# Attention scores by four stacked products a chunk in place of six, with the parts summed by VectorE

**Trace summary.** One profiled execution on the slowest core, in us unless ns is written; L12 is line 12 of the kernel. 1 busy time (PEld: TensorE's weight loads), 2 busy tenths in 40 slices (PEclk: granted clock), 3 DMA queues, 4 the chain that ended last, 5 costly groups with the idle time before them and its releaser, 6 DMA issues.

```text
span 1325.1 us, 20954 instructions
## 1 busy us (share of the span) xinstructions
PE 1318.8 (100%) x7058; PEld 1165.3 (88%) x7058; DVE 918.9 (69%) x2111; ACT 768.6 (58%) x1867; POOL 311.1 (23%) x274
## 2 busy tenths in 40 slices
PE   9999999999999999999999999999999999999999
PEld 8989989999998999999899999988888888888887
DVE  5877879688787968878796887877649762322232
ACT  5986757576675757667575766745538652222222
POOL 5532223121222212122221212211111111111111
PEclk9999999999999999999999999999999999999999
DMA  7531313031130303112130311243729641111110
GB/s 295 175 108 41 100 29 100 22 107 37 40 100 29 100 22 106 37 42 99 29 100 23 106 37 43 74 139 76 255 62 330 237 140 47 47 40 40 47 39 28
DMA packets 61580, 116.81 MB, mean 88 GB/s; under 512 B 11849, under 2 KB 20297, under 8 KB 61361
## 3 DMA queue, kind: packets, MB, share of 16 engines
q1 hardware_dynamic: 44496, 81.11, 18.7%
q10 hardware_dynamic: 10880, 20.97, 4.5%
q0 software_dynamic: 6112, 13.56, 3.3%
HBM read 91.28 MB, written 27.08 MB: 89 GB/s over the span
## 4 chain that ended last, share of the span: by engine, by line
PE 95%; DVE 2%; DMA 1%; ACT 1%; SPq 1%; issue 0%; DVEq 0%
PE h_ps L730 29%; PE y_ps L745 29%; PE h_ps L842 13%; PE y_ps L856 13%; PE av_ps L711 3%; PE s_ps L695 3%; DMA table<-rows_t_hi 1%; PE t_ps L702 1%; PE t_ps L828 1%; PE s_ps L850 1%; PE av_ps L850 1%; DVE weights_lo L1228 0%; DVE g_lo L1243 0%; ACT soft L980 0%; SPq L406 0%
## 5 line engine op out<-in xcount | busy, mean ns | idle before, releaser
L1264 DVE CUSTOM_DVE_ANT_0 products<-scratch,wide 128x512 f32<-128x512 f32 x297 | 287.4, 968 | 8.1 <-DVE logits L1264 0.5
L730 PE MATMUL h_ps<-rows_t_hi,weights_lo 128*128 128x384 f32 (+1 forms) x772 | 260.9, 338 | 0.0
L730 PE MATMUL h_ps<-rows_t_hi,weights_hi 128*128 128x384 f32 (+1 forms) x772 | 260.0, 337 | 0.0
L1032 ACT ACTIVATE scratch<-h_ps 128x384 f32<-128x384 f32 x192 | 94.6, 492 | 284.8 <-PE h_ps L730 281.2
L730 PE MATMUL h_ps<-rows_t_lo,weights_hi 128*128 128x384 f32 (+1 forms) x772 | 258.8, 335 | 0.0
L745 PE MATMUL y_ps<-weights_hi,g_lo 128*128 128x512 f32 x576 | 228.0, 396 | 0.9 <-DVE g_lo L1243 0.8
L745 PE MATMUL y_ps<-weights_lo,g_hi 128*128 128x512 f32 x576 | 226.4, 393 | 0.0
L745 PE MATMUL y_ps<-weights_hi,g_hi 128*128 128x512 f32 x576 | 225.9, 392 | 0.0
L1243 DVE TENSOR_TENSOR g_lo<-scratch,g_hi 128x384 fp32r<-128x384 f32 x192 | 119.9, 625 | 84.7 <-ACT g_hi L963 82.3
L551 POOL TENSOR_TENSOR qk_lo<-qk_raw,qk_hi 128x768 fp32r<-128x768 f32 x66 | 124.8, 1891 | 135.4 <-ACT qk_hi L963 135.4
L730 PEld LDWEIGHTS h_ps<-rows_t_hi,weights_lo 128*128 128x128 f32 x772 | 145.1, 188 | 12.0 <-DVE rows_t_lo L1197 4.5
(11 more groups left out here) (184 smaller groups left out, 2402.6 us busy)
## 6 DMA issues: line engine op xcount, KB each, us to landing
qk_raw<-in_qk SPq DMA_DIRECT2D x66, 384.0 KB, 3.0
expert_raw<-in_w ACTq DMA_DIRECT2D x25, 512.0 KB, 6.1
expert_raw<-in_w SPq DMA_DIRECT2D x21, 512.0 KB, 5.6
out<-scratch SPq DMA_DIRECT2D x12, 768.0 KB
x_rows<-scratch SPq DMA_DIRECT2D x12, 768.0 KB
v_raw<-in_v SPq DMA_DIRECT2D x66, 128.0 KB, 2.1
scratch<-in_w ACTq DMA_DIRECT2D x15, 512.0 KB
wide<-in_w_out SPq DMA_DIRECT2D x7, 512.0 KB, 5.1
```

The source lines that it names most:

```text
L730: mm = pe.matmul(h_ps[f % 2][:, begin:end], w[:, f // PAIR, kt, fs], x[:, z, kt, begin:end], start=kt == 0 and n == 0, stop=kt == KT - 1 a ...
L1032: act.activation(r_buf[f % 2], h_ps[f % 2][:, 0:TOK], ACT.Relu).then_inc(r_done, 1)
L1264: dve.tensor_tensor_reduce(products[:, :], x2_sb[:, t, :], gate_w[:, e, :], 1.0, 0.0, ALU.mult, ALU.add, logits[:, t, e:e + 1]).then_inc(d ...
```

**Timings so far.**

- time, median of three runs: 1327.66 us
- span of the profiled execution: 1325.1 us
- PE busy, share: 1318.8 us, 100%
- DVE busy, share: 918.9 us, 69%
- ACT busy, share: 768.6 us, 58%
- POOL busy, share: 311.1 us, 23%
- chain that ended last: PE 95%, of it score products (L695) 3%, value products (L711) 3%
- ACT exponentials (L980): x528, 120.6 us, mean 303 ns
- DVE dot products (L1264): x297, 287.4 us, mean 968 ns
- POOL rest of q and k (L551): x66, 124.8 us, mean 1891 ns
- ACT relu (L1032), square (L1036), g_hi (L963), v_hi (L963), mean: 492, 520, 527, 419 ns
- DVE scalar-tensor-tensor for x2 (L1253), 128x512, mean, 300 to 380 us: 748 ns
- moved by DMA: 116.81 MB

**Reference program.**

```python
def _attn_ref(q, k, v):                      # (8, 8, 576, 64), chunks of 64
    scores = scale * np.matmul(q_c, k_c.transpose(0, 1, 2, 4, 3))
    scores = scores - np.max(scores, axis=-1, keepdims=True)
    attn = np.exp(scores)
    attn = attn / (np.sum(attn, axis=-1, keepdims=True) + 1e-09)
    out = np.matmul(attn, v_c)

def _moe_ref(x, w_in, w_out, s, b):          # 4608 x 512, 512 x 2048, 2048 x 512
    h = x @ w_in
    r = np.maximum(h, 0.0)
    g = s * (r * r) + b
    return (g @ w_out)

def _moe2_ref(x, w_skip, w_gate, w1, w2):    # eight experts, 512 x 1024 and 1024 x 512
    do_compute = x @ w_skip > 0
    logits = xc @ w_gate
    e_idx = np.argmax(logits, axis=1)        # each kept token goes to one expert
    ...
        h = np.maximum(xc[mask] @ w1[e], 0.0)
        y[mask] = gate_w[mask, None] * (h @ w2[e])
    out[do_compute] = xc + y
```

**Modification.** q comes in 64 rows for four pairs of heads, twice, once on each half of the partitions; so does k. A copy with a scale of one on the lower half of the partitions and zero on the upper keeps the high part of q on the lower half and nothing on the upper; the subtraction that follows leaves the low part below and, above, the whole of q rounded to fp32r. k is split in the usual way on both halves. One product of `q_stack` by the two parts of k side by side gives 256 columns for one pair of heads: four a chunk instead of six, over two PSUM banks (`s_ps` and `av_ps` as one tile). ScalarE copies one part of the scores to SBUF, VectorE adds the other and takes the maximum, and the exponentials read SBUF over 128 partitions. The order of the stages on ScalarE and VectorE changes, new waits guard the shared banks, and one buffer for relu and square takes the place of two. The dot products become scalar-tensor-tensor instructions. An input buffer is added for the experts.

```diff
-            qk_raw = att("qk_raw", [P, SLOTS, 6 * P], F32)
+            qk_raw = att("qk_raw", [P, SLOTS, 8 * P], F32)
             v_raw = att("v_raw", [P, 4 * D], F32)
-            qk_top = att("qk_hi", [P, 6 * P], F32R)
-            qk_rest = att("qk_lo", [P, 6 * P], F32R)
+            qk_split_sb = att("qk_hi_lo", [P, 12 * P], F32R)
+            s_rest = att("scores_lo", [P, 4, CHUNK], F32)
...
-        q_hi, q_lo = (a[:, 0:2 * P].rearrange("p (J n) -> p J n", J=2) for a in (qk_top, qk_rest))
-        k_hi, k_lo = (a[:, 2 * P:6 * P].rearrange("p (J n) -> p J n", J=2) for a in (qk_top, qk_rest))
+        q_stack, k_hi, k_rest = (qk_split_sb[:, n * 4 * P:(n + 1) * 4 * P] for n in range(3))
+        k_both = qk_split_sb[:, 4 * P:12 * P].rearrange("p (l n) -> p l n", l=2)
...
-        s_blocks = s_ps[:, :].rearrange("p (j x t) -> p j x t", j=4, x=2)
+        pair_ps = pb("pair_ps", [P, 1024])
+        s_ps, av_ps = (pair_ps[:, n * 512:(n + 1) * 512] for n in range(2))
+
+        s_blocks = pair_ps[:, :].rearrange("p (j l x t) -> p j l x t", j=4, l=2, x=2)
...
-                pool.wait_ge(qk_hi, n - CPT + 1)
-                pool.tensor_tensor(qk_rest[:, :], qk_raw[:, c % SLOTS, :], qk_top[:, :].bitcast(F32),
+                pool.wait_ge(qk_hi, 2 * (n - CPT) + 1)
+                pool.tensor_tensor(q_stack, qk_raw[:, c % SLOTS, 0:4 * P], q_stack.bitcast(F32),
+                                   ALU.subtract).then_inc(qk_split, 1)
+                pool.wait_ge(qk_hi, 2 * (n - CPT) + 2)
+                pool.tensor_tensor(k_rest, qk_raw[:, c % SLOTS, 4 * P:8 * P], k_hi.bitcast(F32),
                                    ALU.subtract).then_inc(qk_split, 1)
...
             def attention(stage, n, c):
                 if stage == "B":
-                    pe.wait_ge(qk_split, n - CPT + 1)
-                    pe.wait_ge(exp_done, n)
-                    for J in range(2):
-                        for m, (qt, kt) in enumerate(((q_lo, k_hi), (q_hi, k_lo), (q_hi, k_hi))):
-                            mm = pe.matmul(s_ps[:, J * 256:(J + 1) * 256], qt[:, J, :],
-                                           kt[:, J, :], start=m == 0, stop=m == 2)
+                    pe.wait_ge(qk_split, 2 * (n - CPT + 1))
+                    pe.wait_ge(x_ready, n if c == 0 else n - 1)
+                    if not (isinstance(n, int) and n == CPT):
+                        pe.wait_ge(scores_summed, n - CPT)
+                    for j in range(4):
+                        js = slice(j * P, (j + 1) * P)
+                        mm = pe.matmul(pair_ps[:, j * 256:(j + 1) * 256], q_stack[:, js], k_both[:, :, js],
+                                       start=True, stop=True)
                     mm.then_inc(scores_done, 1)
                 if stage == "C":
                     pe.wait_ge(probs_done, n + 1)
@@ -706,6 +717,7 @@
                     pe.wait_ge(v_split, n - CPT + 1)
                     pe.wait_ge(probs_kept, n + 1)
                     pe.wait_ge(x_ready, n)
+                    pe.wait_ge(scores_summed, n - CPT + (1 if c == CPT - 1 else 2))
...
                 if stage == "A":
                     act.wait_ge(qk_in[z2], 16 * loads)
                     act.wait_ge(scores_done, n)
-                    keep(qk_top[:, :], qk_raw[:, z2, :]).then_inc(qk_hi, 1)
+                    act.activation(q_stack, qk_raw[:, z2, 0:4 * P], ACT.Identity, scale=low_half).then_inc(qk_hi, 1)
+                    keep(k_hi, qk_raw[:, z2, 4 * P:8 * P]).then_inc(qk_hi, 1)
                 if stage == "B":
+                    act.wait_ge(scores_done, n + 1)
+                    for x in range(2):
+                        xs = slice(64 * x, 64 * x + 64)
+                        last = keep(s_rest[xs, :, :], s_blocks[xs, :, 1, x, :])
+                    last.then_inc(scores_kept, 1)
+                if stage == "B2":
                     act.wait_ge(max_done, n + 1)
                     act.activation(row_bias[:, :], row_max[:, :], ACT.Copy, scale=-SCALE).then_inc(row_bias_done, 1)
                     act.wait_ge(row_bias_done, n - CPT + 1)
-                    for x in range(2):
-                        xs = slice(64 * x, 64 * x + 64)
-                        for h in range(4):
-                            last = act.activation(probs[xs, c % 2, h, :], s_blocks[xs, h, x, :], ACT.Exp,
-                                                  bias=row_bias[xs, h:h + 1], scale=SCALE)
+                    for h in range(4):
+                        last = act.activation(probs[:, c % 2, h, :], probs[:, c % 2, h, :], ACT.Exp,
+                                              bias=row_bias[:, h:h + 1], scale=SCALE)
                     last.then_inc(exp_done, 1)
...
-                act.activation(r_buf[f % 2], h_ps[f % 2][:, 0:TOK], ACT.Relu).then_inc(r_done, 1)
+                act.activation(u_buf[f % 2], h_ps[f % 2][:, 0:TOK], ACT.Relu).then_inc(r_done, 1)
 
             def hi_of_g(i, f):
                 act.wait_ge(r_done, FT * i + f + 1)
-                act.activation(u_buf[f % 2], r_buf[f % 2], ACT.Square).then_inc(u_done, 1)
+                act.activation(u_buf[f % 2], u_buf[f % 2], ACT.Square).then_inc(u_done, 1)
...
-                    order = {1: "AgCDB", FT - 1: "DgCAB"}.get(f, "CgADB")
+                    order = {1: "AgCDB", FT - 1: "DgCAB"}.get(f, "CgBAD")
                     for name in order:
                         if name == "g":
                             hi_of_g(i, f)
                         for stage, c in waiting:
                             if stage == name:
                                 attention(stage, CPT * (i + 1) + c, c, 1 - z, i + 1)
+                    for stage, c in waiting:
+                        if stage == "B":
+                            attention("B2", CPT * (i + 1) + c, c, 1 - z, i + 1)
...
-                    dve.wait_ge(scores_done, n + 1)
+                    dve.wait_ge(scores_kept, n - CPT + 1)
                     for x, xs in enumerate(halves):
-                        last = dve.tensor_reduce(row_max[xs, :], s_blocks[xs, :, x, :], AX.X, ALU.max)
-                    last.then_inc(max_done, 1)
+                        last = dve.tensor_tensor(probs[xs, c % 2, :, :], s_blocks[xs, :, 0, x, :], s_rest[xs, :, :], ALU.add)
+                    last.then_inc(scores_summed, 1)
+                    dve.wait_ge(scores_summed, n - CPT + 1)
+                    dve.tensor_reduce(row_max[:, :], probs[:, c % 2, :, :], AX.X, ALU.max).then_inc(max_done, 1)
...
-                    dve.tensor_tensor_reduce(products[:, :], x2_sb[:, t, :], gate_w[:, e, :], 1.0,
-                                             0.0, ALU.mult, ALU.add, logits[:, t, e:e + 1]).then_inc(dots_done, 1)
+                    dve.scalar_tensor_tensor(products[:, :], x2_sb[:, t, :], 1.0, gate_w[:, e, :], ALU.mult, ALU.mult,
+                                             accum_out=logits[:, t, e:e + 1]).then_inc(dots_done, 1)
...
-                    order = "DCBg" if f == FT - 1 else "CBgD"
+                    order = "DCBg" if f == FT - 1 else "CgBD"
...
-        a = a.reshape(b, 2, 2, 2, chunks, 64, d)
-        return a.transpose(0, 4, 3, 6, 2, 1, 5).reshape(b * chunks, 2 * d, 4 * 64)
-
-    k = np.zeros((b * chunks, 2, d, 2, 2, 128), inputs["k"].dtype)
-    for r in range(2):
-        k[:, r, :, :, r, :] = turned(inputs["k"]).reshape(b * chunks, 2, d, 2, 128)[:, r]
+        a = a.reshape(b, 2, 4, chunks, 64, d).transpose(0, 3, 5, 2, 1, 4).reshape(b * chunks, d, 8 * 64)
+        return np.concatenate([a, a], axis=1)
```

More of the change, by code:

```diff
@@ L95, in chunked_attention_moe @@
         GL = sb("g_lo", [P, 2, TOK], F32R)
-        scratch = sb("scratch", [P, 4 * TOK + SUB * DM], F32)
+        scratch = sb("scratch", [P, 2 * TOK + SUB * DM], F32)
         products = sb("products", [P, DM], F32)
@@ L107, in chunked_attention_moe @@
         row_bias = sb("row_bias", [P, 4], F32)
-        s_col = sb("s_col", [P, 1], F32)
-        b_col = sb("b_col", [P, 1], F32)
+        columns = sb("columns", [P, 3], F32)
+        s_col, b_col, low_half = (columns[:, n:n + 1] for n in range(3))
         logits = sb("logits", [P, SUB, E + 1], F32)
@@ L154, in chunked_attention_moe @@
             soft = att("soft", [P, 2, 4, CHUNK], F32)
-        expert_raw = sb("expert_raw", [P, 5 * STAGE], F32)
-        idx, next_held, held, sent = (sb(name, [P, 2], I32) for name in ("idx", "next_held", "held", "sent"))
+        expert_raw = sb("expert_raw", [P, 6 * STAGE], F32)
+        records_held = sb("records_held", [P, 8], I32)
+        idx, next_held, held, sent = (records_held[:, 2 * n:2 * n + 2] for n in range(4))
         blank = TH[:, KT * TOK:KT * TOK + 2 * ROWS // P].bitcast(I32)
-        q_hi, q_lo = (a[:, 0:2 * P].rearrange("p (J n) -> p J n", J=2) for a in (qk_top, qk_rest))
-        k_hi, k_lo = (a[:, 2 * P:6 * P].rearrange("p (J n) -> p J n", J=2) for a in (qk_top, qk_rest))
+        q_stack, k_hi, k_rest = (qk_split_sb[:, n * 4 * P:(n + 1) * 4 * P] for n in range(3))
```

(38 more changed lines are left out.)

**Predicted.** TensorE was taken to bound the kernel in the eleven stretches carrying attention; 15 us saved on score products, less 3 us of new waits, gave 1316 us, range 1310 to 1331 us.

**Effect.** About level: a run takes 0.41% more time than it did.

The changed kernel took 1332.78 us (median of four runs, 1331.66 to 1335.09) against 1327.71 us for the kernel before (median of four): a ratio of 1.0041, 95% interval 1.0029 to 1.0053, so slower by about 0.4%. The forecast was 1316 us with a range of 1310 to 1331 us.

The account below looks back on a forecast made before the run.

Parts of the forecast that it names:

- What bounds the kernel, and what four products save: Eleven stretches carrying next-tile attention: TensorE sets the pace; four score products of six per chunk save 15 us.
- some chunks lose a little, 3 us in all: TensorE's value products and scores, now sharing both banks: waits in some chunks cost 3 us in all.
- one margin, 0.4 us: End of h to the value product: other engines' work counted at 4.4 us, product due at 4.8 us.
- ScalarE about even: ScalarE per chunk: two 0.37 us copies and 0.4 us of wider split added, four of eight 303 ns exponentials lost.
- over 70 us of VectorE: 297 dot products on VectorE: 985 ns each against 748 ns as scalar-tensor-tensor, giving back over 70 us.
- The way to the other side: GpSimd slows VectorE, dots gain nothing, each chunk waits 0.5 us: 33 us lost, 15 won, 1346 us; slower 0.19.

**Why the prediction was wrong.**

The main cause of the 1332.78 us: in each of ten tiles TensorE waited 1.33 us ahead of the last value product, for a VectorE subtraction queued behind the routing. With the routing moved behind that subtraction and nothing else the changed kernel took 1317.95 us. The second part is the first tile, 4.44 us longer: with GpSimd's long additions there cut to one column it took 78.94 us instead of 83.14 us.

**What bounds the kernel, and what four products save: right.** The forecast took 0.115 us for a score product of 256 columns and so 15 us off TensorE. A score step went from 0.95 to 0.71 us, 0.24 us for each of 66 chunks, 15.8 us. With the waits of the later tiles gone, a tile took 75.72 us against 77.20 us before the change.

**The failed step: "some chunks lose a little, 3 us in all".** The forecast put the waits at 3 us; they took some 19 us, 13.3 us in the ten later tiles and 5.9 us in the first one (an estimate: the 4.44 us by which it grew and the 1.48 us that its products should have saved). That is more than the 15.8 us gained.

*The last value product of each tile, the main cause.* In ten tiles TensorE stood still for 1.33 us on average, 13 us in all, against 14 to 15 us that the products save there; the ten tiles together took 771.42 us after 771.99 us. It waited for VectorE's subtraction for the last chunk's turned probabilities, which stood behind eight routing instructions. Moving those behind the subtraction took the changed kernel from 1332.8 to 1317.95 us and the ten tiles to 757.2 us, and gave the kernel before nothing (1327.15 us).

The forecast worked out one margin, 0.4 us, from the end of h through ScalarE's and VectorE's work to the ordinary value product, and took it for all. For the ordinary step it was right, and no wait showed there. In the changed kernel VectorE's sum ended 0.43 us ahead of the product:

```profile
321.62 0.86 DVE L1201 TENSOR_TENSOR soft<-pair_ps,scores_lo 64x256 f32<-64x256 f32 x2 [0.20 <-ACT scores_lo L975]
...
322.91 0.28 PE L723 MATMUL pair_ps<-probs_t_hi,v_lo 128*128 128x256 f32 x1
```

But the last value product is issued inside the h products, after three of twelve, some 1.5 us earlier in its step than the others, and VectorE has the routing just ahead of it. There was 0.4 us to spare there before the change. Against it stand 0.95 us by which ScalarE's step got longer, 0.43 us for a routing instruction that GpSimd now held up (0.61 us instead of 0.18), and 0.26 us by which TensorE arrives earlier, since its own steps are shorter. With 0.1 us from the end of the subtraction to the start of the product that adds up to the measured 1.33 us.

*"ScalarE about even": wrong, and it was the source.* The forecast added busy times, and one of them was mis-sized: it priced the exponentials at their recorded 303 ns, so four fewer of eight would save 1.2 us a chunk. But eight of them took 1.84 us from start to end, 0.23 us apart, and four over all partitions take 1.07 us: 0.77 us saved. ScalarE's busy time rose from 768.6 to 803.4 us, 0.5 us a chunk. For the wait even that is not the measure. What counts is when the step ends: the scores now go from ScalarE (copy, 0.77 us) to VectorE (sums and maximum, 1.3 us) and back, and in the step of the last chunk, with no q and k left to split, ScalarE idles for 1.38 us of that. Before, it idled 0.40 us there. The saving on the exponentials is spent on the copy, and what stands in order behind it (relu, square, the copy of the value product, then VectorE's rest, dots and routing) is 0.95 us later. With one exponential in place of four, 0.56 us less for ScalarE, the wait fell from 1.33 to 0.91 us and the kernel to 1326.84 us: so ScalarE's length is passed on. That the hand-over to VectorE made it longer is read from the rows. No run took it out by itself, and none undid the new order of the stages on the two engines, which is part of the same change.

*The first tile: 4.44 us, not in the sum at all.* There GpSimd also adds up the weights for the bias. GpSimd and VectorE in the changed kernel, just ahead of the scores of a chunk, and these scores:

```profile
59.97 2.69 POOL L593 TENSOR_TENSOR bias<-bias,scratch 128x512 f32<-128x512 f32 x2
60.30 0.42 DVE L1207 TENSOR_REDUCE row_sum<-soft 128x4 f32<-128x256 f32 x1 [1.37 <-ACT soft L997]
60.76 0.56 DVE L1209 TENSOR_SCALAR row_sum_eps<-row_sum 128x4 f32<-128x4 f32 x1
...
61.56 1.37 DVE L1214 TENSOR_TENSOR soft<-soft,row_inv 128x256 f32<-128x256 f32 x1
62.86 1.21 DVE L1250 TENSOR_TENSOR weights_lo<-scratch,weights_hi 128x1024 fp32r<-128x1024 f32 x1
...
64.57 0.86 DVE L1219 TENSOR_TENSOR rows_t_lo<-pair_ps,rows_t_hi 64x256 fp32r<-64x256 f32 x2
...
65.53 0.71 PE L706 MATMUL pair_ps<-qk_hi_lo 128*128 128x256 f32 x4 [0.63 <-issue]
```

The scores (L706) start at 65.53 us, 0.1 us after the rows are done, although TensorE was through with the turning products at 64.9 us: the wait is the one that came with the shared banks, since before the scores did not have to wait for these rows. The rows are late because the multiplication takes 1.37 us, where it takes 0.42 us elsewhere, while GpSimd's additions run. With those additions cut to one column the first tile took 78.94 us instead of 83.14 us (78.70 us before). Taking the rows ahead of g and of the turned probabilities in that tile did not help (1333.71 us). GpSimd's additions were there before the change, and the multiplication took 1.38 us in five chunks then too; but TensorE was busy 78.54 of the 78.70 us, so they cost nothing that shows. The new wait made TensorE feel them. Without the long additions the four waits at the scores still came to 1.6 us, about what the products save in the tile.

**The dot products: wrong in size and in reason, and without effect.** The forecast let the other form give back over 70 us of VectorE. It gave 48 us (287.4 to 239.6 us), none of it by the form: put into the kernel before by itself it took 967 ns against 968 ns, and the kernel 1327.41 us. In both traces a dot product that meets no GpSimd work takes 0.69 us. 50 of 297 start while GpSimd subtracts for q and k; they take 2.3 us before and 1.2 to 1.4 us after, because the one subtraction of 768 columns, 1.85 us, is now two of 512 columns, 1.30 us each. Their mean went from 2.34 to 1.38 us, and 50 times 0.96 us is the whole gain of 48 us. Such a pair before (the POOL row, then the DVE row):

```profile
344.49 2.10 POOL L551 TENSOR_TENSOR qk_lo<-qk_raw,qk_hi 128x768 fp32r<-128x768 f32 x1 [3.46 <-ACT qk_hi L963]
...
344.80 2.34 DVE L1264 CUSTOM_DVE_ANT_0 products<-scratch,wide 128x512 f32<-128x512 f32 x1
```

And after, where the dot product first waits for the subtraction ahead, and then the next subtraction (1.75 us instead of 1.30) for the dot product:

```profile
351.24 1.29 DVE L1286 SCALAR_TENSOR_TENSOR products<-scratch,wide 128x512 f32<-128x512 f32 x1
...
351.94 1.75 POOL L560 TENSOR_TENSOR qk_hi_lo<-qk_raw,qk_hi_lo 128x512 fp32r<-128x512 f32 x1
```

The Trainium skill, "SBUF — State Buffer", section "SBUF: two separate sides", says that VectorE and GpSimd share one pair of ports as an exclusive lock: whichever starts first holds it for the whole instruction, a GpSimd instruction, or a VectorE one in a two-port mode or (against a GpSimd instruction that reads SBUF) with two SBUF inputs. These traces agree: the dots (0.69 to 1.4 us or 2.3 us) and the multiplication (0.42 to 1.37 us) are stretched, while sums and subtractions with one input in PSUM stay at 0.42 us each whether GpSimd works or not. The order counts too: in the changed kernel 40 dots that had started some 0.6 us ahead of GpSimd's subtraction for v stayed at 0.69 us. The small addition of epsilon, with one SBUF input, is stretched as well (0.17 to 0.56 us and up to 1.30 us); the traces don't show in which mode it ran.

**The way to the other side** that the forecast named, waits of 0.5 us in each chunk by GpSimd's longer subtractions, 1346 us, did not happen as such: 14 waits, not 66, ten of them behind the routing. Parts of it did. The form of the dot products gained nothing, and in the first tile the scores waited for the rows; but GpSimd's subtractions came in shorter pieces and slowed VectorE less.

**What stays open.** The last tile and the experts' part took 1.3 us more than before (448.3 us against 447.0 us), which the forecast had left out. With the routing moved they took 449.1 us in the changed kernel and 447.0 us in the kernel before, so this comes with the change; the diff changes their input buffers, and no run isolates that. The start took 1.25 us more in the profiled execution (first x2 product at 28.64 us instead of 27.39 us). But the changed kernels of the experiments, with the same start, had it at 27.1 to 27.9 us, and the kernel before with nothing but its routing moved at 28.7 us, so this goes with the execution and isn't put down to the change.

**What to carry to other kernels.**

When the bounding engine gets less to do, every other engine's deadline moves forward. Look for the consumer with the least time to spare, not for the usual step: here one product a tile, issued early and behind a rare block of work on another engine, took back 13 of the 15.8 us that 66 chunks gave. Judge a supporting engine by when its step ends, hand-overs included, and not by its busy time. Price an instruction by the time until the next one starts, not by its recorded duration. Where a wait has no named releaser, list the conditions of the instruction and see which was met last; then move the work ahead of it before giving up the change: here that turned 0.4% slower into 0.7% faster.

**What the runs showed of the hardware.**

- A dot product of 512 elements with its sum takes 0.69 us and 0.08 us to read the accumulator, as tensor-tensor-reduce and as scalar-tensor-tensor alike.
- The stretch of a VectorE instruction with two SBUF inputs goes with the length of the GpSimd instruction that it meets: 2.3 us beside one of 1.85 us, 1.4 us beside one of 1.30 us, from 0.69 us. Cutting GpSimd's subtraction into shorter instructions lowered VectorE's worst case, though GpSimd had a third more columns to subtract and its busy time rose from 311 to 379 us.
- GpSimd is held the other way round: a subtraction of 128x512 that started during a dot product took 1.75 us instead of 1.30 us.
- Even four columns are held: the addition of epsilon to 128x4 took up to 1.30 us instead of 0.17 us. The sum over 128x256 just ahead of it, also from SBUF, stayed at 0.42 us beside GpSimd work.
